# High and low parts moved behind the Gram copy, the gate and the norm in a chunked delta-rule kernel

**Profile.** The page is one execution under the profiler, slowest core; times in us unless marked ns, Lnnn a source line. Parts: engine busy times, 40 slices in busy tenths (PEclk is TensorE's granted clock), DMA queues, the critical chain, the costliest instruction groups (busy, mean ns, idle before and its releaser), DMA issues.

```text
span 1348.9 us, 36680 instructions
## 1 busy us (share of the span) xinstructions
PE 1209.7 (90%) x15975; PEld 1069.3 (79%) x15975; DVE 681.7 (51%) x1170; ACT 586.2 (43%) x1145; POOL 516.8 (38%) x340
## 2 busy tenths in 40 slices
PE   3666998888888998898898898999999999999998
PEld 1345888888888888888888888899888888888886
DVE  5676666666566666665666666644521221212111
ACT  4354544454444554454545444554523232323222
POOL 2656656565565555665665556520000000000000
PEclk9978988898899998988988989999999999999999
DMA  3212000000000000000000010004300000000000
GB/s 98 84 58 66 15 26 26 25 26 26 26 26 26 26 20 9 25 26 26 26 26 26 26 26 14 14 9 154 101 24 24 24 24 24 24 24 24 1 24 24
DMA packets 40334, 44.50 MB, mean 33 GB/s; under 512 B 6000, under 2 KB 34288, under 8 KB 39792
## 3 DMA queue, kind: packets, MB, share of 16 engines
q1 hardware_dynamic: 40176, 42.15, 10.3%
HBM read 32.70 MB, written 9.44 MB: 31 GB/s over the span
## 4 chain that ended last, share of the span: by engine, by line
PE 59%; DVE 18%; POOL 8%; ACT 7%; issue 6%; DMA 2%; SPq 0%; DVEq 0%; ACTq 0%; POOLq 0%
PE bank L1226 15%; PE bank L1241 15%; PE bank L1188 12%; PE bank L1201 7%; DVE bank L901 5%; POOL Noff L627 5%; ACT NA_hi L670 3%; POOL small L605 3%; DVE Pm L915 2%; PE bank L1102 2%; PE bank L1073 2%; PE bank L1104 2%; DVE NA_lo L885 1%; PE bank L1088 1%; DVE Tm L910 1%
## 5 line engine op out<-in xcount | busy, mean ns | idle before, releaser
L627 POOL TENSOR_TENSOR Noff<-NA_hi,const 128x1024 f16<-128x1024 f16 (+1 forms) x192 | 366.1, 1912 | 366.1 <-ACT NA_hi L670 177.5
L1016 DVE TENSOR_TENSOR g_lo<-gg,g_hi 128x512 fp32r<-128x512 f32 x96 | 66.5, 692 | 277.8 <-ACT gg L812 277.7
L1201 PE MATMUL bank<-hid_hi,wo_hi 128*128 128x128 f16 x864 | 175.2, 233 | 1.0 <-DVE hid_lo L963 1.0
L1201 PE MATMUL bank<-hid_lo,wo_hi 128*128 128x128 f16 x864 | 175.7, 234 | 0.0
L1201 PE MATMUL bank<-hid_hi,wo_lo 128*128 128x128 f16 x864 | 175.5, 234 | 0.0
L1188 PE MATMUL bank<-xT_hi,wg_hi 128*128 128x128 f16 x864 | 170.2, 229 | 1.5 <-DVE xT_lo L946 1.5
L1188 PE MATMUL bank<-xT_hi,wg_lo 128*128 128x128 f16 x864 | 169.6, 228 | 0.0
L1188 PE MATMUL bank<-xT_lo,wg_hi 128*128 128x128 f16 x864 | 169.2, 228 | 0.0
L809 ACT ACTIVATE g_hi<-bank 128x512 fp32r<-128x512 f32 x96 | 57.5, 599 | 255.8 <-PE bank L1226 255.8
L1188 PE MATMUL bank<-xT_hi,wv_hi 128*128 128x128 f16 x864 | 158.3, 220 | 0.9 <-DVE hid_lo L963 0.9
L1188 PE MATMUL bank<-xT_lo,wv_hi 128*128 128x128 f16 x864 | 158.0, 219 | 0.0
(11 more groups left out here) (147 smaller groups left out, 3401.2 us busy)
## 6 DMA issues: line engine op xcount, KB each, us to landing
stage<-w_out SPq DMA_DIRECT2D x7, 768.0 KB, 4.6
k_raw<-k_tok SPq DMA_DIRECT2D x24, 192.0 KB, 2.4
q_raw<-q_col SPq DMA_DIRECT2D x48, 96.0 KB, 2.5
v_raw<-v_tok SPq DMA_DIRECT2D x24, 192.0 KB, 2.7
x_col<-x2T SPq DMA_DIRECT2D x24, 192.0 KB, 2.0
xt_lo<-x_col SPq DMA_DIRECT2D x6, 768.0 KB, 4.4
out_col<-ot SPq DMA_DIRECT2D x6, 768.0 KB, 3.5
stage<-w_in SPq DMA_DIRECT2D x3, 1024.0 KB, 6.2
```

Source lines behind the costliest of these rows:

```text
L627: nc.gpsimd.tensor_tensor(Noff[:, u.par, level % 2, hs, :], NA_hi[:, u.tri, hs, 0, :], mask, ALU.mult).then_inc(s_pm, 1)
L1016: nc.vector.tensor_tensor(g_lo[:, x.f % 4, :], gg[:, x.f % 2, :], g_hi[:, x.f % 4, :].bitcast(F32), ALU.subtract).then_inc(s_glo, 1)
L1201: mm = nc.tensor.matmul(psO[:, k * P:(k + 1) * P], w[:, f, k * P:(k + 1) * P], x[:, n % 2, m * P:(m + 1) * P], start=(f == 0 and i == 0 an ...
```

**Old kernel.**

| what | value |
|---|---|
| time, median of three runs | 1347.55 us (1347.15 to 1350.7) |
| profiled execution | 1350.8 us, span 1348.9 us |
| TensorE busy | 1209.7 us (90%) |
| VectorE busy | 681.7 us (51%) |
| ScalarE busy | 586.2 us (43%) |
| GpSimd busy | 516.8 us (38%) |
| chain that ended last | PE 59%; DVE 18%; POOL 8%; ACT 7%; issue 6%; DMA 2% |

**Computes.**

```
k_n = k / (norm(k) + 1e-6)
for t in range(768):
    y[t]  = q[t] @ state
    state = state + beta[t] * outer(k_n[t], v[t] - k_n[t] @ state)
x  = y as 3072 tokens x 384
xn = x / sqrt(mean(x*x) + 1e-6) * rms_g
x  = (silu(xn @ w_gate) * (xn @ w_val)) @ w_out          # 384 -> 1536 -> 384
h  = x @ w_in                                            # 384 -> 2048 -> 384
out = (h * tanh(softplus(h))) @ w_out2
```

**Modification.** The high part of a Gram block (NA_hi, ScalarE) is copied at the inversion step after its own instead of at its own, behind that step's other copies. The low part (NA_lo, VectorE) is formed two steps behind the Gram step instead of one; KT's low part stays one behind. The high part of the gated product moves from piece 1 to piece 3 of the next block, its low part from piece 3 to piece 5. The scaling of the key's norm moves from VectorE's "eps" step to the next preparation step, "inv", just ahead of the reciprocal. In the set-up, weight loads are issued ahead of the loads of keys and queries instead of behind them.

```diff
--- before.py
+++ after.py
@@ -541,11 +541,11 @@
                     load_v(Unit(c + 2))
                 if c >= 1:
                     store_x2(Unit(c - 1))
+                for n in W_LOADS.get(c, ()):
+                    load_w(n)
                 if 2 <= c + 5 < UNITS:
                     load_q(Unit(c + 5))
                     load_k(Unit(c + 5))
-                for n in W_LOADS.get(c, ()):
-                    load_w(n)
 
 
             def load_x(t):
@@ -662,12 +662,22 @@
         @block.scalar
         def _(act):
             def inv(step, u):
-                src = xbank(u, step)[:, :]
+                copies(step, u)
+                n = imm(u, step) - 1
+                if n > 0:
+                    high_of(Unit(IMM_STEP[n][0]), IMM_STEP[n][1])
+
+            def high_of(u, step):
+
                 if step[:2] == "GA":
                     i = int(step[2])
                     act.wait_ge(s_gd, gram(u, i))
                     h = i // 2 * HH + i % 2
-                    nc.scalar.copy(NA_hi[:, u.tri, h:h + 3:2, :, :], src.rearrange("p (m w t) -> p m w t", m=2, w=2)).then_inc(s_nhi, 1)
+                    nc.scalar.copy(NA_hi[:, u.tri, h:h + 3:2, :, :],
+                                   xbank(u, step)[:, :].rearrange("p (m w t) -> p m w t", m=2, w=2)).then_inc(s_nhi, 1)
+
+            def copies(step, u):
+                src = xbank(u, step)[:, :]
                 if step == "P1a":
                     act.wait_ge(s_pkc, u.count(1, 1))
                     if u.back(3).exists():
@@ -756,7 +766,7 @@
                         act.wait_ge(s_hid, n - 1)
                     nc.scalar.activation(sil[:, n % 2, :], psG[:, :], ACT.Silu, scale=1.0 / W_SCALE).then_inc(s_sil, 1)
                 owner, gated = splits(u, block)
-                if gated and piece == 1:
+                if gated and piece == 3:
                     n = group(owner, gated)
                     act.wait_ge(s_hid, n + 1)
                     if n >= 2:
@@ -848,11 +858,13 @@
                         dve.wait_ge(s_len, u.count(1, 0))
                     nc.vector.tensor_reduce(ss, k_sq[:, :, :], AX.X, ALU.add).then_inc(s_prep, 1)
                     return
-                dve.wait_ge(s_prep, u.count(PREP_N, PREP.index(step)))
                 if step == "eps":
+                    return
+                if step == "inv":
                     dve.wait_ge(s_len, u.count(1, 1))
                     nc.vector.tensor_scalar(y, y, 1e-6, 1.0 / K_SCALE, ALU.add, ALU.mult).then_inc(s_prep, 1)
-                elif step == "inv":
+                dve.wait_ge(s_prep, u.count(PREP_N, PREP.index(step)))
+                if step == "inv":
                     nc.vector.reciprocal(r, y).then_inc(s_prep, 1)
                 elif step == "kn":
                     loaded(dve, s_k, u, k_loads)
@@ -886,9 +898,10 @@
                                             NA_hi[:, u.tri, h:h + 3:2, :, :], ALU.subtract).then_inc(s_iev, 1)
 
             def inv(step, u):
-                n = imm(u, step) - 1
-                if n > 0:
-                    low_of(Unit(IMM_STEP[n][0]), IMM_STEP[n][1])
+                n = imm(u, step)
+                for back, kind in ((2, "GA"), (1, "KT")):
+                    if n > back and IMM_STEP[n - back][1][:2] == kind:
+                        low_of(Unit(IMM_STEP[n - back][0]), IMM_STEP[n - back][1])
                 if in_act(step):
                     return
                 dve.wait_ge(s_imm, imm(u, step))
@@ -957,7 +970,7 @@
                     dve.wait_ge(s_mmm, mmm(u, block))
                     nc.vector.tensor_tensor(psV[:, :], psV[:, :], sil[:, n % 2, :], ALU.mult).then_inc(s_hid, 1)
                 owner, gated = splits(u, block)
-                if gated and piece == 3:
+                if gated and piece == 5:
                     n = group(owner, gated)
                     dve.wait_ge(s_hhi, n + 1)
                     nc.vector.tensor_tensor(hid_lo[:, n % 2, :], psV[:, :], hid_hi[:, n % 2, :], ALU.subtract).then_inc(s_hlo, 1)
```

**Estimate beforehand.** TensorE was taken to bound the first phase, where the change acts; 2.2 + 0.8 - 0.8 + 0.5 = 2.7 us a unit, over about 20 full units 54 us, gave 1293 us, range 1258 to 1328 us.

**Effect.** Faster: a run takes 6.3% less time than it did.

| what | value |
|---|---|
| time after, median of four runs | 1263.9 us (1262.94 to 1264.36) |
| time before beside it, median of four runs | 1348.66 us |
| ratio after / before | 0.937, 95% interval 0.9353 to 0.9386 |
| profiled execution after | span 1261.1 us (before: 1348.9 us) |

The change saves 84.8 us; the forecast was 54 us, with 1258 to 1328 us as range. All of it lies ahead of the second feed-forward block: in the profiled executions, whose spans are 87.8 us apart, its first matmul starts at 862.1 us instead of 949.9 us, and from there it takes 384.8 us in both to the start of the last matmul of its first product. (So TensorE's first phase ended at 949.9 us before. The 845 us named above is not quite the end of GpSimd's work either: it thins out there, and its last operation starts at 925.17 us.)

A forecast was written before the change was run, and what follows sets the result against it.

The forecast's parts named there:

- Faster, because the stand behind the power goes: VectorE's 3.10 us stand ahead of Tm and Pm should go, saving the Tm wait, 2.2 us a unit; faster 0.88.
- Half of the wait for Pm stays, and new waits cost 0.8 us a unit: TensorE's Pm wait, 1.6 us a unit: half stays behind the state's update in VectorE's queue; new waits perhaps 0.8 us.
- A sixth of the clock's loss comes back, 0.5 us a unit: First phase: granted clock 0.91 costs about 3 us more a unit; a sixth of it, 0.5 us, returns.
- The Gram parts give slack, not time: Later NA_hi and NA_lo break the ScalarE-VectorE lockstep (0.65 us at each of four NA_lo); TensorE does not wait there.
- The gated product's pieces are off the path: Moved pieces free ScalarE of part of 136.3 us of waiting, off the path.
- No gain was counted in the set-up: The prediction has no term for the set-up's loads; it sums only about 20 full units, 54 us.
- Slower through later masks: Later NA_hi delays GpSimd's masks; TensorE's P steps wait about 2 us a unit beyond the gain: 1385 us; slower 0.07.

**Why the prediction was right, and where a term was off.**

**The main cause.** In every unit (128 of the 3072 tokens) VectorE stood still for 3.10 us: the tiny scaling of the key's norm was next in its queue, and GpSimd's power, which makes its input, was not done. Behind it in the queue were Tm and Pm, the copies out of PSUM that TensorE's next matmuls read. One preparation step later the scaling finds the power done 2.1 us before (424.40 and 426.51 us in the trace after). With this move alone the kernel took 1275.87 us against 1349.83 us: 74 of the 85 us. With it alone taken back out of the kernel after, the time rose from 1263.9 to 1317.62 us. About half of the 74 us is TensorE's clock, which fell behind the waits: kept busy by added matmuls during the same waits, the old kernel took 1312.08 us against 1349.92 us.

**Faster, because the stand behind the power goes: right.** In the old kernel VectorE waited 52.7 us at 17 places for the power between 200 and 800 us, in the new one at none. TensorE's wait for Tm (35.0 us in that stretch) went with it. The forecast put the next preparation step some 7 us later, a fifth of a unit; in the old trace it is 4.9 us (434.40 to 439.28 us), which was still enough.

**Half of the wait for Pm stays, and new waits cost 0.8 us a unit: right in the half, but by luck, and 0.6 us short in the new waits.** Between 200 and 700 us Pm still costs 10.3 us in 15 waits, 0.7 us a unit. The forecast gave a reason for the half that stays (the state's update is ahead of Pm in VectorE's queue) and none for the half that goes. What went is 0.77 us of that same update: its scaling takes 0.43 instead of 1.20 us, as the last section shows. With the norm's move alone, where it takes 0.43 us, TensorE's longest wait for Pm is 0.8 us; with the Gram parts alone, where it takes 1.20 us, it is 1.5 us. The new waits, for the evacuation Tt and for a low part of the Gram block, are 12.2 and 9.4 us over 16 and 15 times, 1.4 us a unit. In all TensorE's idle time in a unit fell from 3.87 to 2.08 us.

**A sixth of the clock's loss comes back, 0.5 us a unit: the term that was mis-sized.** All of it came back: the granted clock is 1.00 in every window of 100 us between 200 and 700 us, where it was 0.91 to 0.93. The same matmuls of a unit take 30.49 us of busy time at a clock of 1.00 instead of 33.38 us at 0.91, in a unit that was longer than most. With TensorE kept busy by added matmuls in the same two waits, a unit of the old kernel takes 34.46 us instead of the mean of 36.57 us: 2.1 us a unit by the clock, four times the 0.5 us in the sum. The old kernel's trace showed where it went: directly behind the two waits TensorE ran at its lower level of 1.2 GHz. Windows of the kernel before (columns: span, PE busy, granted clock, DMA share, GB/s):

```profile
401.00:404.00 3.00, 3.00 (x37) 0.50 0.02 5
404.00:407.00 3.00, 3.00 (x38) 0.50 0.00 0
407.00:410.00 3.00, 3.00 (x65) 1.00 0.03 5
...
434.00:437.00 3.00, 1.07 (x20) 1.00 0.22 63
437.00:440.00 3.00, 1.75 (x21) 0.62 0.02 5
440.00:443.00 3.00, 3.00 (x59) 0.81 0.00 0
```

One wait for Pm ended at 401.0 us; in the next unit the wait for Tm ended at 435.65 us and that for Pm at 438.25 us. At a granted clock of 0.50 TensorE is busy all the time and gets through 37 or 38 matmuls in 3 us; in the next 3 us, at 1.00, it is 65. From 407 to 437 us every such window is at 1.00. The forecast took the clock's loss from the average over 100 us and gave back a sixth by feel, instead of reading that it belongs wholly to the stretch behind the waits.

**The Gram parts give slack, not time: right for the whole, not alone.** Added to the norm's move and the order of loads they bring 3.0 us (1266.86 to 1263.9 us), and a unit with the norm's move alone already takes 32.73 us against 32.57 us. On the old kernel, however, the Gram parts with the order of loads took it to 1315.23 us although both waits stayed: 34.34 us for a unit at a clock of 1.00 throughout, idle for 3.84 us. So two parts that each recover the same clock do not add up: 74 us (the norm's move) and 35 us (the Gram parts with the order of loads) alone, 85 us together, and the order of loads is part of the 35 as of the 85.

**The gated product's pieces are off the path: right.** Put back, the kernel took 1263.15 us.

**No gain was counted in the set-up: missed.** Weight loads ahead of the loads of keys and queries brought 9.0 us (1275.87 to 1266.86 us, beside the norm's move). The diff showed the move; the prediction passed over it.

**Slower through later masks: did not happen.** The forecast's way to a slower kernel was that later Gram copies delay GpSimd's masks until TensorE waits for them. No wait of TensorE for a mask is listed between 200 and 700 us.

**In sum.** The forecast was 2.7 us a unit, 2.2 of it from waits and 0.5 from the clock. Measured were 4.0 us on the mean unit (36.57 to 32.57 us); in one unit the idle time gave 1.8 us, and the clock gave 2.1 us by the run with the added matmuls. The waits were thus sized about right, and what lies beyond the 54 us is the clock and the set-up; the measured 1263.9 us is near the lower end of the range, 1258 us.

What stays open: why the clock stays up in most units with the Gram parts alone, whose idle time is as long as before. The runs show that it does, not why: even in that one run, behind a wait of 1.68 us for Tm and one of 1.53 or 1.54 us for Pm, it was 0.50 in one unit and 1.00 in another.

**What to carry to other kernels.**

A wait of TensorE, where TensorE bounds the kernel, is paid twice if the granted clock falls behind it: read the clock in short windows directly after the wait, and price the matmuls run at the lower level with the wait. An in-order engine that is half idle can still hold it up, when a tiny operation in its queue waits for a slow neighbour; take that operation to a place where its input has long been ready. Parts of a change that mend the same stretch do not add up, so each is best measured both alone and taken away from the whole.

**What the runs showed of the hardware that was not expected.**

The scaling of the state (128x384, f32) on VectorE took 1.19 or 1.20 us before, and 0.43 us after, in every unit that their timelines list between 200 and 640 us. Before, it began while a GpSimd mask was running, one of 2.12 us from 435.04 us. VectorE's timeline of the kernel before:

```profile
436.19 1.20 DVE L942 TENSOR_SCALAR St<-St,keep 128x384 f32<-128x384 f32 x1
```

After, it began at 424.19 us, ahead of the mask, which took 2.23 instead of 2.12 us (GpSimd's timeline of the kernel after):

```profile
424.37 2.23 POOL L627 TENSOR_TENSOR Noff<-NA_hi,const 128x1024 f16<-128x1024 f16 x1
```

The kernel after has both cases in itself. In the last unit where a mask still runs at this place, no power is just ahead of the mask in GpSimd's queue; the mask starts first, and the scaling takes 1.20 us again (VectorE's line, then GpSimd's):

```profile
782.36 1.20 DVE L955 TENSOR_SCALAR St<-St,keep 128x384 f32<-128x384 f32 x1
...
781.22 2.12 POOL L627 TENSOR_TENSOR Noff<-NA_hi,const 128x1024 f16<-128x1024 f16 x1 [0.43 <-DVE Tt L921]
```

At 808.51 us, with GpSimd idle, it takes 0.42 us. The scaling stands ahead of Pm in VectorE's queue, so its 0.77 us is part of what the Pm wait lost; that it came with the norm's move shows in the run with the norm's move alone, where it also takes 0.43 us, while it takes 1.20 us with the Gram parts alone. The Trainium skill, page "SBUF — State Buffer", section "Who interferes with whom", says that VectorE's two-port operations and GpSimd share one port pair, which whoever issues first holds for the whole instruction. The trace agrees with it: 1.20 us behind the mask, 0.43 us ahead of it. No run here moved the mask alone, and none shows whether the scaling is such a two-port operation.

And equal idle time did not mean an equal clock: a unit with 3.87 us of idle time ran at 0.91 before, one with 3.84 us at 1.00 with the Gram parts alone.
